# Keys and queries split once a tile and kept in DRAM as stacks of two copies, with the fifth tile among the early float32 pairs

### What does this kernel compute?

```python
def _attn_ref(q, k, v, n_global, n_local):
    scores = scale * np.matmul(q, k.transpose(0, 1, 3, 2))
    ...
    bias = -slopes[:, None, None] * dist[None, :, :]
    scores = np.where(keep, scores + bias[None], -1000000000.0)
    scores = scores - np.max(scores, axis=-1, keepdims=True)
    a = np.exp(scores)
    a = a / (np.sum(a, axis=-1, keepdims=True) + 1e-09)
    return np.matmul(a, v)

def _moe_ref(x, w_in, w_out):
    h = x @ w_in
    return np.maximum(0.01 * h, h) @ w_out

def _moe2_ref(x, w_in, w_out, a, b):
    h = x @ w_in
    P = a[0] + a[1] * h + a[2] * h * h + a[3] * h * h * h
    Q = 1.0 + np.abs(b[0]) * np.abs(h) + np.abs(b[1]) * h * h
    return (P / (Q + 1e-6)) @ w_out
```

### What does the change do?

The early pairs grow from 18 to 20, so that whole tiles are early, and pair 17 + n - 1 instead of 16 + n - 1 meets step n; the special order of steps 16 and 32 is gone. Keys and queries of a tile are loaded raw once for all four pairs, split once by ScalarE and VectorE, and the high and low parts are stored to DRAM, the keys in two copies. For each pair the parts are loaded back as stacks: high and low queries one above the other in the partitions, keys in two copies, high and low behind each other. The first stores hold the keys of the fifth tile and the global keys (16 DMAs), later ones a tile's keys and queries (12 DMAs).

```diff
-    AHEAD = FIRST + LAG
-    OVER = PAIRS - FIRST + 1
+    AHEAD = FIRST + KD
+    OFFSET = FIRST + 1
+    OVER = PAIRS - OFFSET + 1
+    UNITS = NT - TIL
     W = 2 * P
     COUNTS_DONE = 4
     DISTANCES_DONE = COUNTS_DONE + 4
-    EARLY_WEIGHTS = 5
+    EARLY_WEIGHTS = 6
...
-        return 4 + j % 2 if j < AHEAD else 7
+        return 7 if j >= AHEAD else 2 * (j % 2) if j >= AHEAD - 2 else 4 + j % 2
...
-    def late(n, attend):
-
-        return attend and n % NF == 0 and AHEAD <= FIRST + n < PAIRS
+    def splits_at(n):
+
+        return 1 if n == 1 else 1 + n // KD if n and n % KD == 0 and 1 + n // KD < UNITS else None
...
-        kq_hi = sb("kq_hi", [P, 3 * W], F32R)
-        k_lo = sb("k_lo", [P, 2 * W], F32R)
+        k_stack = sb("k_stack", [P, 2, 2, 2, W], F32R)
+        q_stack = sb("q_stack", [P, 2, 2, P], F32R)
...
+        raw = [cut(4608, KD, P), cut(5120, KD, P)]
+        raw_glob = cut(5120, KD, NGLOB)
+        part_high = [cut(3072, KD, P), cut(3584, KD, P)]
+        high_glob = cut(3584, KD, NGLOB)
+        part_low = [cut(4096, KD, P), cut(5632, KD, P)]
+        low_glob = cut(5632, KD, NGLOB)
+        k_split = nc.dram_tensor("k_split", [B, KD, 2, D, 2, 2, S], F32, kind="Internal").ap()
+        q_split = nc.dram_tensor("q_split", [B, KD, 2, D, 2, S], F32, kind="Internal").ap()
...
-        def twice_fills(j):
-
-            return sum(2 * (1 + len(key_window(tile_of(m // KD)[1]))) for m in range(AHEAD + (j - AHEAD) % 2, j + 1, 2))
+        def stack_fills(j):
+
+            same_slot = [tile_of(m // KD)[1] for m in range(AHEAD + (j - AHEAD) % 2, j + 1, 2)]
+            return sum(3 if t else 2 for t in same_slot)
+
+        def stores(u):
+
+            return 16 + 12 * u
...
+            def load_raw(u):
+
+                b_, t = tile_of(TIL + u)
+                tok = slice(P * t, P * t + P)
+                if u == 0:
+                    sp.wait_ge(s_ready, 2 * FIRST)
+                else:
+                    sp.wait_ge(kq_lo_done, 2 * u)
+                sp.dma_start(raw[0], k[b_].rearrange("g p s -> p g s")[:, :, tok]).then_inc(raw_in, 16)
+                if u == 0:
+                    sp.dma_start(raw_glob, k[b_].rearrange("g p s -> p g s")[:, :, 0:NGLOB]).then_inc(raw_in, 16)
+                else:
+                    sp.dma_start(raw[1], q[b_].rearrange("g p s -> p g s")[:, :, tok]).then_inc(raw_in, 16)
+
+            def store_keys(u, parts, cols):
+                b_ = tile_of(TIL + u)[0]
+                for h in range(2):
+                    rows = slice(h * D, (h + 1) * D)
+                    for hl in range(2):
+                        for copy in range(2):
+                            sp.dma_start(k_split[b_, :, copy, :, h, hl, cols].rearrange("g d s -> d g s"),
+                                         parts[hl][rows]).then_inc(kq_stored, 16)
+
+            def store_split(u):
+
+                b_, t = tile_of(TIL + u)
+                tok = slice(P * t, P * t + P)
+                sp.wait_ge(kq_lo_done, 2 * u + 1)
+                store_keys(u, (part_high[0], part_low[0]), tok)
+                sp.wait_ge(kq_lo_done, 2 * u + 2)
+                if u == 0:
+                    store_keys(u, (high_glob, low_glob), slice(0, NGLOB))
+                    return
+                for h in range(2):
+                    rows = slice(h * D, (h + 1) * D)
+                    for hl, part in enumerate((part_high[1], part_low[1])):
+                        sp.dma_start(q_split[b_, :, hl, :, h, tok].rearrange("g d s -> d g s"),
+                                     part[rows]).then_inc(kq_stored, 16)
+
+            def load_stacks(j):
 
                 i, hp = divmod(j, KD)
                 b_, t = tile_of(i)
-                if j == AHEAD:
-                    sp.wait_ge(s_ready, 2 * FIRST)
+                if hp == 0:
+                    sp.wait_ge(kq_stored, 16 * stores(i - TIL))
                 if j >= AHEAD + 2:
-                    sp.wait_ge(kq_lo_done, 2 * (j - AHEAD - 1))
-                keys = kq_in[:, j % 2, 0:2 * W].rearrange("p (h c) -> p h c", h=2)
-                queries = kq_in[:, j % 2, 2 * W:].rearrange("p (h c) -> p h c", h=2)
-                k2, q2 = (x[b_, hp].rearrange("(h d) s -> d h s", h=2) for x in (k, q))
-                for copy in range(2):
-                    rows = slice(copy * D, (copy + 1) * D)
-                    sp.dma_start(queries[rows], q2[:, :, P * t:P * t + P]).then_inc(kq_in_s[j % 2], 16)
-                    for c0, k0, n in key_window(t):
-                        sp.dma_start(keys[rows, :, c0:c0 + n], k2[:, :, k0:k0 + n]).then_inc(kq_in_s[j % 2], 16)
+                    sp.wait_ge(s_ready, 2 * (j - 1))
+                keys = k_stack[:, j % 2].bitcast(F32).rearrange("p h l c -> p (h l) c")
+                split = k_split[b_, hp].rearrange("c d h l s -> (c d) (h l) s")
+                sp.dma_start(q_stack[:, j % 2].bitcast(F32), q_split[b_, hp, :, :, :, P * t:P * t + P].rearrange("l d h s -> (l d) h s")
+                             ).then_inc(kq_in_s[j % 2], 16)
+                for c0, k0, n in key_window(t):
+                    sp.dma_start(keys[:, :, c0:c0 + n], split[:, :, k0:k0 + n]).then_inc(kq_in_s[j % 2], 16)
 
             def load_values(i):
                 b_, t = tile_of(i)
-                if 2 <= i < TIL + 2:
+                if 2 <= i < TIL + 3:
                     sp.wait_ge(o_ready, KD * (i - 1))
                 elif i >= 2:
...
-                load_twice(AHEAD)
+                load_raw(0)
                 load_weights(0, 4)
+                load_values(TIL + 1)
+                load_weights(0, 5)
                 sp.wait_ge(table_done, H)
-                load_values(TIL + 1)
-                for j in range(AHEAD + 1, PAIRS):
-                    load_twice(j)
-                    f = j - AHEAD - 1 + EARLY_WEIGHTS
+                load_raw(1)
+                store_split(0)
+                store_split(1)
+                for j in range(AHEAD, PAIRS):
+                    i, hp = divmod(j, KD)
+                    load_stacks(j)
+                    f = j - AHEAD + EARLY_WEIGHTS
                     if f < NF:
                         load_weights(0, f)
-                    if j % KD == 2 and j // KD + 1 < NT:
-                        load_values(j // KD + 1)
+                    if i + 1 < NT and hp == 0:
+                        load_raw(i + 1 - TIL)
+                    if i + 1 < NT and hp == 2:
+                        load_values(i + 1)
+                    if i + 1 < NT and hp == 3:
+                        store_split(i + 1 - TIL)
...
             def scores(j):
 
                 c = half0(j)
-                pe.wait_ge(kq_lo_done, 2 * (j - AHEAD + 1))
+                pe.wait_ge(kq_in_s[j % 2], 16 * stack_fills(j))
                 if j == AHEAD:
                     pe.wait_ge(x_copied, 2 * (AHEAD - 1))
                 else:
                     pe.wait_ge(max_done, 2 * j)
                 for h in range(2):
                     dst = ps[:, s_slot(j, h)[0], s_slot(j, h)[1] + c * P:s_slot(j, h)[1] + W]
-                    queries = kq_hi[:, 2 * W + h * P:2 * W + (h + 1) * P]
-                    keys = slice(h * W + c * P, (h + 1) * W)
-                    pe.matmul(dst, queries, kq_hi[:, keys], start=True, stop=False)
-                    pe.matmul(dst, queries, k_lo[:, keys], start=False, stop=True).then_inc(s_ready, 1)
+                    queries = q_stack[:, j % 2, h]
+                    for hl in range(2):
+                        mm = pe.matmul(dst, queries, k_stack[:, j % 2, h, hl, c * P:], start=hl == 0, stop=hl == 1)
+                    mm.then_inc(s_ready, 1)

             def transpose_p(j):
 
                 pe.wait_ge(scaled, 2 * j + 2)
-                if 2 <= j < AHEAD:
+                if 2 <= j < AHEAD - 2:
                     pe.wait_ge(pt_copied, j - 1)
+                elif j == AHEAD:
+                    pe.wait_ge(x_copied, 2 * AHEAD)
+                elif j > AHEAD:
+                    pe.wait_ge(x_lo_done, 2 * (j - AHEAD))
...
-                j = FIRST + n
+                j = OFFSET + n
                 last_pair = attend and AHEAD < j <= PAIRS
                 if last_pair:
                     transpose_p(j - 1)
-                if last_pair and n % NF == 0:
-
-                    product_out(n - LAG, 0)
-                    weighted_values(j - 1)
-                    product_out(n - LAG, 1)
-                    if j < PAIRS:
-                        scores(j)
-                    product_in(n)
-                    return
...
-                for s in range(AHEAD + 3):
-                    if 2 <= s < AHEAD:
+                for s in range(AHEAD):
+                    if s >= 2:
                         early_scores(s)
-                    if s == AHEAD + 2:
-                        product_in(0, 0, SPLIT)
-                    if 0 <= s - 2 < AHEAD:
                         transpose_p(s - 2)
-                    if 0 <= s - 3 < AHEAD - 1:
```

(86 more changed lines are left out.)

### Where does the old version spend its time?

The page is one execution under the profiler, slowest core; times in us unless marked ns, Lnnn a source line. Parts: engine busy times, 40 slices in busy tenths (PEclk is TensorE's granted clock), DMA queues, the critical chain, the costliest instruction groups (busy, mean ns, idle before and its releaser), DMA issues.

```text
span 660.3 us, 9393 instructions
## 1 busy us (share of the span) xinstructions
PE 625.3 (95%) x2904; PEld 496.8 (75%) x2904; DVE 478.8 (73%) x974; ACT 366.6 (56%) x765; POOL 473.6 (72%) x598
## 2 busy tenths in 40 slices
PE   3998999989989999999999999999999999999996
PEld 2556777777767777777888888888888888888885
DVE  4774877777788778774322239988888888888885
ACT  4673555555455555553222237666676666776664
POOL 5678777877767777777666676777777777766652
PEclk9999999999999999999999999999999999999999
DMA  6663443541312131201233320000010000000001
GB/s 176 180 195 95 117 133 94 165 118 49 85 44 80 49 81 49 51 21 37 97 95 97 96 95 1 1 1 1 0 65 0 1 0 1 31 34 1 0 1 64
DMA packets 67799, 41.31 MB, mean 63 GB/s; under 512 B 13984, under 2 KB 62112, under 8 KB 67744
## 3 DMA queue, kind: packets, MB, share of 16 engines
q1 hardware_dynamic: 67744, 40.66, 21.3%
HBM read 37.49 MB, written 3.15 MB: 62 GB/s over the span
## 4 chain that ended last, share of the span: by engine, by line
PE 75%; DVE 14%; ACT 4%; issue 3%; POOL 2%; DMA 0%; SPq 0%; DVEq 0%; ACTq 0%
PE ps L632 38%; PE ps L601 28%; DVE kq_hi L966 6%; DVE k_lo L963 4%; ACT kq_hi L754 4%; PE ps L533 4%; PE ps L521 2%; POOL arena L432 2%; PE ps L545 1%; PE ps L506 1%; PE ps L522 1%; DVE arena L957 1%; DMA counts<-in_n_local_dram 0%; DVE g_lo L1016 0%; POOL arena L446 0%
## 5 line engine op out<-in xcount | busy, mean ns | idle before, releaser
L601 PE MATMUL ps<-xT_hi,wi_hi 128*128 128x512 f32 x384 | 152.4, 397 | 0.8 <-issue 0.4
L601 PE MATMUL ps<-xT_hi,wi_lo 128*128 128x512 f32 x384 | 150.4, 392 | 0.0
L601 PE MATMUL ps<-xT_lo,wi_hi 128*128 128x512 f32 x384 | 149.9, 390 | 0.0
L423 POOL TENSOR_TENSOR wo_lo<-w_raw,wo_hi 128x512 fp32r<-128x512 f32 x96 | 132.5, 1380 | 8.0
L412 POOL TENSOR_TENSOR wi_lo<-w_raw,wi_hi 128x512 fp32r<-128x512 f32 x96 | 124.1, 1293 | 7.9
L421 POOL TENSOR_SCALAR wo_hi<-w_raw 128x512 fp32r<-128x512 f32 x96 | 61.2, 638 | 51.2 <-PE ps L632 51.2
L407 POOL TENSOR_SCALAR wi_hi<-w_raw 128x512 fp32r<-128x512 f32 x96 | 59.5, 620 | 46.9 <-PE ps L601 46.9
L1016 DVE TENSOR_TENSOR g_lo<-ps,g_hi 128x512 fp32r<-128x512 f32 x96 | 66.0, 687 | 32.9 <-ACT g_hi L818 32.6
L818 ACT ACTIVATE g_hi<-ps 128x512 fp32r<-128x512 f32 x96 | 57.8, 603 | 52.8 <-DVE ps L1010 45.0
L601 PEld LDWEIGHTS ps<-xT_hi,wi_hi 128*128 128x128 f32 x384 | 72.3, 188 | 14.9 <-issue 1.4
L601 PEld LDWEIGHTS ps<-xT_hi,wi_lo 128*128 128x128 f32 x384 | 72.1, 188 | 14.4
(11 more groups left out here) (79 smaller groups left out, 1178.4 us busy)
## 6 DMA issues: line engine op xcount, KB each, us to landing
w_raw<-in_moe_w_in_dram SPq DMA_DIRECT2D x32, 256.0 KB, 2.8
w_raw<-in_moe_w_out_dram SPq DMA_DIRECT2D x32, 256.0 KB, 3.0
arena<-in_k_dram SPq DMA_DIRECT2D x52, 112.0 KB, 2.6
arena<-in_q_dram SPq DMA_DIRECT2D x60, 64.0 KB, 2.3
arena<-in_v_dram SPq DMA_DIRECT2D x12, 256.0 KB, 3.1
out_dram<-arena SPq DMA_DIRECT2D x12, 256.0 KB, 2.3
arena<-in_v_dram SPq DMA_DIRECT2D x10, 192.0 KB, 2.7
arena<-in_k_dram SPq DMA_DIRECT2D x4, 448.0 KB, 5.3
```

The lines of the kernel that those rows point to most:

```text
L423: pool.tensor_tensor(wo_lo[:, n % 2], src, wo_hi[:, n % 2].bitcast(F32), ALU.subtract).then_inc(wo_lo_done, 1)
L601: mm = pe.matmul(dst, ws[:, n % 2, w], xs[:, kd, tok], start=i == 0, stop=i == 3 * KD - 1)
```

### What were the times without the change?

| | |
|---|---|
| median of 3 runs | 662.77 us (661.88 to 663.53) |
| profiled execution, its own time | 662.12 us |
| its span | 660.3 us |
| TensorE busy | 625.3 us, 95% of the span |
| VectorE, ScalarE, GpSimd busy | 478.8, 366.6, 473.6 us |
| granted TensorE clock | 1.0 throughout |
| DMA | 41.31 MB, mean 63 GB/s |

### What did the forecast say?

The prediction took TensorE to set the pace from about 60 to 300 us; its terms, -17 (steps) + 1 (moved pairs) + 14 (seam) = -2 us, gave 661 us, range 651 to 671.

### Did it help?

The edit cost 0.86% of the run time.

| | before | after |
|---|---|---|
| median | 662.36 us (4 runs) | 668.5 us (667.7 to 669.73, 4 runs) |
| ratio to before | | 1.0086, 95% interval 1.0069 to 1.0103: slower by 0.86%, clear of the noise |
| span of the profiled execution | 660.3 us | 666.4 us |
| TensorE / VectorE / ScalarE busy | 625.3 / 478.8 / 366.6 us | 624.1 / 423.4 / 351.3 us |
| granted TensorE clock, mean | 1.0 | 0.98 |

It came out 6.1 us above it, inside the range of 651 to 671. Slower had been given a chance of 0.42, the same as faster.

A forecast was written before the change was run, and what follows sets the result against it.

The forecast's parts named there:

- Slower: Outcome of the whole kernel taking longer than before: chance 0.42, against 0.42 for faster and 0.16 for within 0.3%.
- the seam: Between early pairs and steps: splits, 28 stores and a load before the scores, estimated to cost 14 us.
- The gain in the steps: In steps of about 8 us, scores would wait for loads alone: 17 us saved, at most 19.7.
- The two parts: In the steps: 12.7 us of score waits in 27 places, plus 27 x 0.26 us from starting on a drained array.
- The moved pairs: Two pairs moved into the float32 start: counted as 1 us lost, with no row to price them.
- a stall of 21 us as a bound: Between early pairs and steps: TensorE's upper-bound wait, from a 30 us series with some 9 us covered.
- This discount: Between early pairs and steps: TensorE's stall estimated at 14 us, not 21, because many packets are small.
- Its 17.6 us for packets: Stores and first stack load: 4096 + 3072 + 1280 packets at 33 ns on one of 16 engines.
- Its cover: TensorE's work before it meets the first stack's scores: three blocks of 12 matmuls, some 9 us at 2.77 a block.
- The forecast's slow case: Whole series paid between early pairs and steps, only the plain 12.7 us wait saved: 672 us.
- Hidden where it was said to be hidden: Later tiles have nearly three steps for the same round trip through DRAM and should hide it.

### Why was the prediction wrong?

**The main cause.** The kernel became 0.86% slower because the first two splits' trip through DRAM leaves TensorE without work at the seam between the early pairs and the steps. Without the 28 stores of that trip (and with a stand-in of the same size loaded for the four pairs that need them) the kernel took 648.4 us, a ratio of 0.9768 to the kernel before, against 1.0086 with them: the stores cost 21 us, the rest of the change gains 15.

**The gain in the steps was right.** The forecast was that 17 us go from the steps when the scores no longer wait for a split on ScalarE and VectorE. From step 4 to step 31 they went from 7.98 to 7.32 us each, 17.9 us in all. The two parts were as argued: 12.1 us of TensorE's idle time became 2.2, and matmuls that no longer start from a drained array overlapped, 8.1 us less busy time for the same number, where the forecast had 7.0.

**The moved pairs came out by luck.** They were counted as 1 us lost, with no row to price them. Done alone, with the split kept in every pair, they measured a ratio of 1.0004, 0.3 us: step 4 starts 4.9 us later, and by step 34, with the special order gone and two pairs fewer in the steps, 1.7 us of that are left in the trace (316.07 against 314.34 us). Neither part was in the forecast.

**The seam is the term that failed, in its size.** The row was foreseen (split, 16 stores, split, 12 stores, load) and added up to 30 us; it took 32.6. The forecast took off 9 us of work that TensorE has meanwhile, which gave a stall of 21 us as a bound, and then set the stall at 14, because many packets are small. This discount rested on the wrong price. The stores do not go at the pace of their packets: SyncE issues one after another, 16 in 11.0 us and 12 in 8.2, 0.69 each, 19.2 us for 28. With a quarter of the packets in every store the time fell by only 3.5 us; with 16 stores instead of 28 by 8.6. The stall measured 21.5 us, as the sum below shows. With its own bound of 21 the forecast would have been -17 + 1 + 21 = +5 us, slower.

**That the bound fits is in part luck.** Its 17.6 us for packets happen to lie near the 19.2 of the issue. Its cover was three blocks of 2.77 us, 8.3 rather than 9; TensorE worked 12.7 us in the row, since part of the work ran at a low clock. So its waits were 19.9 us, and the clock, which the bound does not hold, came on top.

**Left out of the sum: the clock.** After each of the long waits TensorE ran at 0.50 to 0.52 of its full clock for 3 to 5 us, which is the 1.2 GHz level; worked out from the windows that is another 6.6 us, an estimate. The Trainium skill, "TensorE: Matmul & The Clock Gate", section "Part 1: The HAM clock gate", says that the throttled level is the default and that activity releases it; the trace agrees, with 0.51 after a wait of 3.9 us and 1.00 once TensorE had worked on.

**The corrected sum.** Waits of 19.9 and clock of 6.6 us make 26.5. The kernel with the moved pairs alone has a little of both at the same place (2.6 us of waiting, a clock of 0.83 from 60 to 70 us), so what the trip adds is read best against that kernel, whose steps stand in the same order: step 4 begins at 105.22 instead of 83.73 us, 21.5 us later. With 21.5 in place of 14 the forecast's sum (steps, moved pairs, seam) is -17 + 1 + 21.5 = +5.5 us; measured were +6.1. By the same two traces steps 4 to 31 take 197.6 instead of 215.8 us, 18.2 back, which leaves 3.3 us, and their spans are 3.1 us apart (666.4 and 663.3); the medians put the change 0.82% behind that kernel, some 5 us, so two single executions compare only to about 2 us here.

**The forecast's slow case came half true.** It had 672 us if the seam pays the whole series and only the plain wait of 12.7 us is saved. The seam did pay it; the steps saved 17.9 us, not 12.7.

**Hidden where it was said to be hidden.** Later tiles make the same trip and no step waited for it: from 110 to 310 us the only waits of TensorE are 2.2 us, for GpSimd's scaling. DMA engines that are 68% busy instead of 29% show in no wait there.

**Where the row starts also counts.** With the first split moved in front of ScalarE's last three early copies the row began 7.9 us sooner and the kernel took 660.5 us, 0.54% below the kernel before (95% interval 0.34 to 0.73%): the same change then wins. That it stood behind work that had nothing to do with it was seen in the forecast, and not priced as something that TensorE pays in full.

**The end of the kernel.** Of the 6.1 us between the spans before and after, 4.9 are there at step 34 (319.27 against 314.34 us). The other 1.2 us arise at the very end, which the change does not touch, and there the granted clock differs (third column from the end). Before and after:

```profile
655.00:658.00 3.00, 2.13 (x10) 1.41 (x8) 0.00 (x0) 2.40 (x4) 0.00 (x0) 1.00 0.46 180
661.00:664.00 3.00, 2.25 (x6) 1.24 (x4) 0.00 (x0) 1.52 (x3) 0.00 (x0) 0.52 0.65 243
```

Why it fell in the one execution and not in the other stays open. Executions of the kernel before differ among themselves too: a span of 661.4 us at a mean clock of 1.0, and of 663.8 us at 0.994.

### What carries over to other kernels?

When work moves from every step to a round trip through DRAM, look at the first trip on its own: later trips have steps to hide in, the first has only what happens to lie between its start and its use. For stores like these (32 to 128 KB) price it first by the number of DMAs that one queue issues in a row, then by the packets, and put the row as early as its data allows. The waits of 3.9 to 8.2 us here cost TensorE their length and, behind it, a stretch at the lower clock; and a sum that reaches a bound by adding durations from rows should not be cut down by a reason that no row shows.

### What did the runs show of the hardware?

A store of 64 partitions took SyncE about as long to issue with 64 packets as with 256: 0.63 and 0.65 us (four stores in 2.51 and 2.62 us). The Trainium skill, "DMA: Bandwidth & Descriptors", section "Issuing engines are not separate DMA queues", calls the time to initiate a DMA "usually small relative to the DMA itself". For one store the trace agrees, with 0.65 us beside a median of 2.9 us from issue to landing. For many in a row it does not help: the landings overlap and the issues add up, so that 28 of them were 19.2 of 32.6 us.

A TensorE that waited 3.9, 8.2 and 7.8 us came back each time at about half its clock: 12 matmuls took 4.94 us there, where 18 take 4.00 at full clock. The 27 waits of at most 2.0 us in the kernel before left it at 1.00. A wait of 2.6 us in the kernel with the moved pairs alone was followed by a mean of 0.83 from 60 to 70 us, one of 2.7 us near the start of the kernel before by 1.00, so the length of a wait alone does not tell.
